# Batch 0 of a fused attention, gated product and routed experts: its scores with tokens on partitions, its first weight product in halves, its steps respaced

**Profiler page.** The page is one execution under the profiler, slowest core; times in us unless marked ns, Lnnn a source line. Parts: engine busy times, 40 slices in busy tenths (PEclk is TensorE's granted clock), DMA queues, the critical chain, the costliest instruction groups (busy, mean ns, idle before and its releaser), DMA issues.

```text
span 1261.7 us, 18516 instructions
## 1 busy us (share of the span) xinstructions
PE 1206.3 (96%) x6597; PEld 1002.2 (79%) x6598; DVE 665.3 (53%) x1227; ACT 529.7 (42%) x962; POOL 457.2 (36%) x512
## 2 busy tenths in 40 slices
PE   5988899999999999999999999999989999999997
PEld 2766687787788787877778889878869788988887
DVE  6545566667657666666663345652462735225221
ACT  4655445544544544545444344241351624114110
POOL 5554333443434434334334446322222322222122
PEclk7999899999999999999999999999989999999999
DMA  6333122321221222222113033551271635111111
GB/s 256 105 104 117 66 68 76 101 73 60 86 76 68 84 75 76 84 75 102 50 34 117 1 104 132 182 176 42 76 258 48 200 140 178 39 50 50 33 46 41
DMA packets 46612, 118.31 MB, mean 94 GB/s; under 512 B 6785, under 2 KB 7041, under 8 KB 46529
## 3 DMA queue, kind: packets, MB, share of 16 engines
q1 hardware_dynamic: 38416, 95.07, 22.2%
q0 software_dynamic: 8128, 22.34, 5.4%
HBM read 99.52 MB, written 19.13 MB: 94 GB/s over the span
## 4 chain that ended last, share of the span: by engine, by line
PE 83%; DVE 7%; ACT 4%; issue 3%; DMA 2%; POOL 1%; DVEq 0%; ACTq 0%; POOLq 0%
PE bank L1244 25%; PE bank L1246 24%; PE bank L1245 24%; PE bank L1239 3%; PE bank L1276 2%; DVE state_w L954 2%; DMA xg<-x_rows,gather_cur 2%; PE bank L1263 2%; DVE attention L893 1%; ACT y_sb L654 1%; PE bank L1293 1%; ACT state_w L654 1%; DVE g_sb L1090 1%; PE bank L1437 1%; ACT weights L654 1%
## 5 line engine op out<-in xcount | busy, mean ns | idle before, releaser
L584 POOL TENSOR_TENSOR glo<-g_sb,ghi 128x512 fp32r<-128x512 f32 (+1 forms) x108 | 133.7, 1238 | 421.5 <-ACT ghi L654 421.3
L1244 PE MATMUL bank<-aT_hi,state_w 128*128 128x512 f32 x384 | 155.7, 405 | 21.5 <-DVE state_w L954 10.8
L1244 PE MATMUL bank<-w_out,ghi 128*128 128x512 f32 x408 | 173.2, 424 | 0.9 <-POOL glo L584 0.9
L1246 PE MATMUL bank<-w_out,glo 128*128 128x512 f32 x408 | 159.8, 392 | 0.0
L1245 PE MATMUL bank<-w_out,ghi 128*128 128x512 f32 x408 | 159.6, 391 | 0.0
L654 ACT ACTIVATE state_w<-bank 64x512 fp32r<-64x512 f32 x192 | 113.9, 593 | 108.7 <-PE bank L1246 106.0
L954 DVE TENSOR_TENSOR state_w<-bank,state_w 64x512 fp32r<-64x512 f32 x192 | 131.9, 687 | 48.3 <-ACT state_w L654 45.0
L1246 PE MATMUL bank<-aT_hi,state_w 128*128 128x512 f32 x384 | 153.0, 398 | 0.0
L1245 PE MATMUL bank<-aT_lo,state_w 128*128 128x512 f32 x384 | 152.6, 397 | 0.0
L540 POOL TENSOR_TENSOR w_lo<-w_raw,w_hi 128x512 fp32r<-128x512 f32 x112 | 149.3, 1356 | 0.8 <-ACT w_hi L654 0.8
L1090 DVE TENSOR_TENSOR g_sb<-bank,a_sb 128x512 f32<-128x512 f32 (+1 forms) x108 | 70.9, 657 | 147.6 <-PE bank L1246 120.4
(11 more groups left out here) (191 smaller groups left out, 2413.1 us busy)
## 6 DMA issues: line engine op xcount, KB each, us to landing
raw<-w SPq DMA_DIRECT2D x30, 1024.0 KB, 6.0
w_raw<-w_ab SPq DMA_DIRECT2D x56, 512.0 KB, 3.6
x_rows<-y_sb SPq DMA_DIRECT2D x34, 256.0 KB
xt_in<-x_t SPq DMA_DIRECT2D x16, 512.0 KB, 3.5
xn_in<-x_n SPq DMA_DIRECT2D x16, 512.0 KB, 3.4
w_out_raw<-w_o POOLq DMA_DIRECT2D x12, 256.0 KB, 3.1
stbd<-st_bd SPq DMA_DIRECT2D x8, 256.0 KB, 3.8
w_spare_raw<-w_ab SPq DMA_DIRECT2D x4, 512.0 KB, 4.3
```

The costliest lines, as they stand in the source:

```text
L584: pool.tensor_tensor(glo[:, f % 2, 0:cols], g_sb[:, 0:cols], ghi[:, f % 2, 0:cols].bitcast(F32), ALU.subtract).then_inc(g_split, 1)
L1244: T.matmul(acc, hi_s, hi_m, start=start, stop=False)
L1246: return T.matmul(acc, lo_s, hi_m, start=False, stop=stop)
```

**Starting point.**

| | us |
|---|---|
| median of 3 runs | 1258.81 |
| lowest, highest | 1258.62, 1260.93 |
| the profiled execution, its own time | 1263.54 |
| its span | 1261.7 |
| batch 0, first product of stage A | 29.41 |
| stage A of step 2 | 45.54 |
| stage A of batch 1, step 0 | 143.10 |
| first product of stage B in that step | 150.12 |

**Reference program.**

```
scores = scale * matmul(x, state.T); a = softmax(scores)          # per batch, head: 512 tokens x 32 states
xread  = matmul(a, state)
a2     = softmax(scale * matmul(state, x.T)); sread = matmul(a2, x)
x = rows of (xread, sread)                     # 8 batches x (512 + 32) rows x 512
x = ((x @ w_a) * (x @ w_b)) @ w_out            # 512 -> 1536 -> 512
e = argmax(x @ w_gate); out = gate * sigmoid(x @ w_output_gate)[e] * (relu(x @ w1[e]) @ w2[e])
```

**Patch.** It touches the start and batch 0 alone; line numbers are new all over, the work from batch 1 on is in the same order.

1. Batch 0's scores for `a` come from PE with tokens on partitions: 8 fp32 products of 128 columns per quadrant (`xt_in` blocks as weights), into banks 0 and 1. DVE `first_scores` takes the maximum and subtracts straight from the bank. After the softmax PE turns `a` into banks 4 and 5 (`first_turn`), which ACT and DVE split. The scores with states on partitions, still needed for a2, move into steps 1 and 2.
2. SW for h = 0, 1 is made in 256-column halves, all first halves ahead of the second ones; stage A of step 0 needs only the first. Its order is changed so that quadrant 0's products go first. Four banks (6, 7, 2, 3) take the halves, none is used twice.
3. PE gets 4 and 5 more empty bf16 products (`keep_warm`) in the start.
4. In odd steps of batch 0 both SW parts stand in "before". `ATTEND[0]`, A2T, SR of batch 0, norm2, the gate constants (`gate_parts`) and loads of w_out blocks 8 to 11 get other steps.

```diff
+OUT_LATE = {7: (8, 9), 8: (10,), 9: (11,)}
...
-        ATTEND = (((5, 6, 7, 7, 8), (9, 10, 11, 11, 11)), ((0, 2, 4, 4, 4), (6, 8, 10, 10, 10)))
+        FIRST_STEPS = {1: ("SC", 0, 0, 0), 2: ("SC", 0, 1, 0), 3: ("A2T", 0, 0, 0), 4: ("SR", 0, 0, 0),
+                       5: ("A2T", 0, 1, 0), 6: ("SR", 0, 1, 0)}
+        ATTEND = (((4, 5, 7, 7, 6), (8, 9, 10, 10, 10)), ((0, 2, 4, 4, 4), (6, 8, 10, 10, 10)))
...
-                (between if n == 0 or f == 9 else behind).append(("SW", n, h, 1))
-            if b == 0 and 0 < f < 5:
-                behind.append((("SR", "A2T")[f % 2], 0, (f - 1) // 2, 0))
+                (before if n == 0 and f % 2 else between if n == 0 or f == 9 else behind).append(("SW", n, h, 1))
+            if b == 0 and f in FIRST_STEPS:
+                behind.append(FIRST_STEPS[f])
...
-        PROLOGUE = [("SC", 0, 0, 0), ("SC", 0, 1, 0)] + [("SW", 0, h, p) for h in range(2) for p in range(2)]
+        HALVES = (slice(0, 256), slice(256, 512))
+
+        def first_bank(h, half, p):
+            return PS[(6, 2)[half] + h][:, HALVES[p]]
...
-            scores(0, 0)
             stw_hi(0)
-            w_hi(0, 0)
-            scores(0, 1)
-            w_hi(0, 1)
-            for p in range(2):
-                sw_hi(0, 0, p)
-            at_hi(0, 0)
+            first_w_hi(0, 0)
+            exp_e(0, 0)
+            first_w_hi(1, 0)
+            exp_e(0, 1)
+            for h in range(2):
+                first_w_hi(h, 1)
+            first_sw_hi(0, 0)
+            first_at_hi(0)
+            first_sw_hi(1, 0)
             w_hi(0, 2)
-            for p in range(2):
-                sw_hi(0, 1, p)
-            at_hi(0, 1)
+            first_at_hi(1)
+            for h in range(2):
+                first_sw_hi(h, 1)
             wo_hi(0)
             w_hi(0, 3)
...
+            def first_scores(n):
+
+                dve.wait_ge(sct_done, n + 1)
+                wait(dve, e_ready, n)
+                s3 = PS[n][:, :].rearrange("p (a b) -> p a b", b=NS)
+                V.tensor_reduce(mx1[:, :], s3, AX.X, ALU.max).then_inc(mx1_done, 1)
+                dve.wait_ge(mx1_done, n + 1)
+                V.tensor_tensor((at_sb1 if n else at_sb)[:, :].rearrange("p (a b) -> p a b", b=NS), s3,
+                                mx1[:, :].unsqueeze(2).to_broadcast([P, 16, NS]), ALU.subtract).then_inc(e_ready, 1)
...
             keep_warm(9)
-            for step in PROLOGUE:
-                misc(step)
+            for n in range(2):
+                pe.wait_ge(xt1_loaded if n else xt_loaded, 16)
+                pe.wait_ge(stbd_loaded, 16)
+                for t in range(4):
+                    for j in range(2):
+                        last = T.matmul(PS[n][:, t * P:(t + 1) * P], (xt_in1 if n else xt_in)[:, j, t * P:(t + 1) * P],
+                                        stbd[:, n, j, :], start=j == 0, stop=j == 1)
+                last.then_inc(sct_done, 1)
...
+            keep_warm(4)
+            first_sw(0, 0)
+            keep_warm(5)
+            first_turn(0)
+            first_sw(1, 0)
+            for h in range(2):
+                first_sw(h, 1)
+            first_turn(1)
```

More of the change, by code:

```diff
@@ L565, in _ @@
             pool.tensor_tensor(swl[:, :, :], sw_raw[:, :, :], swh[:, :, :].bitcast(F32), ALU.subtract).then_inc(stw_split, 1)
-            w_low(0, 0)
-            w_low(0, 1)
-            for f in range(3):
-                load_wo(f)
+            for half in range(2):
+                for h in range(2):
+                    for k in range(2):
+                        pool.wait_ge(whi0_done, 4 * half + 2 * h + k + 1)
+                        pool.tensor_tensor(WL[:, h, k, HALVES[half]], w_raw[:, h, k, HALVES[half]],
+                                           WH[:, h, k, HALVES[half]].bitcast(F32), ALU.subtract).then_inc(wlo0_done, 1)
+                if half == 0:
+                    for f in range(3):
+                        load_wo(f)
             w_low(0, 2)
@@ L670, in scores, with first_at_hi, first_w_hi, first_sw_hi @@
                 nc.scalar.activation(e, e, ACT.Exp, scale=SCALE).then_inc(e_exp, 1)
+            def first_at_hi(n):
+                act.wait_ge(aT_ready, n + 1)
+                copy(aTh[:, 0, n, :], PS[4 + n][:, :]).then_inc(athi_done, 1)
+            def first_w_hi(h, half):
+                act.wait_ge(w_loaded[h], 16)
+                for k in range(2):
+                    copy(WH[:, h, k, HALVES[half]], w_raw[:, h, k, HALVES[half]]).then_inc(whi0_done, 1)
+            def first_sw_hi(h, half):
+                act.wait_ge(sw0_done, 4 * half + 2 * h + 2)
+                for p in range(2):
+                    for rows, dst in sw_places(0, h, p, 0):
+                        copy(dst[rows, HALVES[half]], first_bank(h, half, p)[rows, :]).then_inc(swhi0_done, 1)
             def at_hi(b, n):
@@ L779, in _ @@
                             sw_hi(n, h, p)
+                        elif kind == "SC":
+                            scores(n, h)
                         elif kind == "YT":
@@ L881, in scores @@
                 step = ("SC", b, n, 0)
[L882 removed]
+                e = at_sb
                 quad = 2 * b + n + 1
                 m_wait(dve, step)
[L885 removed]
+                if b:
+                    V.transpose(e[:, :], m_bank(step)[:, :]).then_inc(e_turned, 1)
                 V.tensor_reduce(mx2[:, n:n + 1], m_bank(step)[:, :], AX.X, ALU.max).then_inc(mx2_done, 1)
@@ L1056, in _ @@
             V.memset(basec[:, :], 0.0).then_inc(rank_consts, 1)
-            scores(0, 0)
-            scores(0, 1)
+            first_scores(0)
+            first_scores(1)
             softmax(0, 0)
-            for p in range(2):
-                sw_low(0, 0, p)
             softmax(0, 1)
-            at_low(0, 0)
-            for p in range(2):
-                sw_low(0, 1, p)
-            at_low(0, 1)
+            first_sw_low(0, 0)
+            first_at_low(0)
+            first_sw_low(1, 0)
+            first_at_low(1)
+            for h in range(2):
+                first_sw_low(h, 1)
             def gate_parts():
@@ L1349, in _, with first_sw, first_turn, first_a @@
             keep_warm(9)
-            for step in PROLOGUE:
-                misc(step)
+            for n in range(2):
[6 more added lines that the diff above has]
+                last.then_inc(sct_done, 1)
+            def first_sw(h, half):
+                pe.wait_ge(stw_split, 1)
+                for p in range(2):
+                    pe.wait_ge(wlo0_done, 4 * half + 2 * h + p + 1)
+                    three(first_bank(h, half, p), swh[:, 2 * h + p, :], swl[:, 2 * h + p, :],
+                          WH[:, h, p, HALVES[half]], WL[:, h, p, HALVES[half]], True, True).then_inc(sw0_done, 1)
+            def first_turn(n):
+                pe.wait_ge(const_loaded, 16)
+                pe.wait_ge(a_norm, n + 1)
+                turn(PS[4 + n], at_sb1 if n else at_sb).then_inc(aT_ready, 1)
+            def first_a(q, which, acc):
+                hi, lo = SWT[:, CHUNK[0, 0, 0], 0, q, :], SWT[:, CHUNK[0, 0, 0], 1, q, :]
+                return three(acc[:, :], hi[:, which * P:(which + 1) * P], lo[:, which * P:(which + 1) * P],
+                             aTh[:, 0, q, :], aTl[:, 0, q, :], q == 0, q == 1)
+            keep_warm(4)
[3 more added lines that the diff above has]
+            first_sw(1, 0)
+            for h in range(2):
+                first_sw(h, 1)
+            first_turn(1)
             for b in range(9):
```

86 lines of the change are left out of this document (57 added, 29 removed).

**Outcome.** The kernel now needs 1.7% less time.

| us | before | changed |
|---|---|---|
| median (4 runs each) | 1259.66 | 1237.70 |
| lowest, highest | 1258.62, 1260.93 | 1237.35, 1238.72 |
| the profiled execution, its span | 1263.54, 1261.7 | 1238.72, 1237.0 |
| stage A of step 0 | 29.41 | 19.53 |
| stage A of step 2 | 45.54 | 35.66 |

The ratio is 0.9827, 95% interval 0.981 to 0.9844: 22.0 us faster, where 23.4 were forecast (1235.4). Up to stage B of batch 1's first step the two traces differ by 24.4 us: 9.9 in the start (45.54 to 35.66), 14.5 in the loop (104.58 to 90.04 us). Behind that point they take 1111.6 and 1111.3 us.

What follows compares the result with a forecast made beforehand. DVE was taken to bound the start, PE's waits and half rate after them batch 0's loop. Gains of 7.3 and 16.1 us, together 23.4, gave 1240.1 profiled and, 0.4% below, median 1235.4; 8-in-10 range 1229 to 1248.

Steps and rivals of the forecast that it cites:

- The start: Up to stage A of step 2: that point at 38.2 us, 7.3 us earlier, bounds 4 to 9.
- the record of a scoring product: PE in the start: 0.21 us per record, 16 records and 3.4 us per quadrant, between bounds 0.11 and twice that.
- The rival that the start gains nothing: Start: dearer scoring, or DVE held by POOL, takes its whole gain; 1242.7 us, chance 0.10.
- DVE's two softmaxes: DVE in the start: from sum to normalised 3.0 us each, done at 16.8 and 19.8 us.
- The chain that I gave ACT: ACT's copies in the start: `a_sb` at 28 us, ACT pacing steps 0 and 1 to 36.3.
- The loop: Batch 0, stage A of step 2 to stage B of batch 1's step 0: 16.1 us less than 104.6.
- Idle time that goes: PE in batch 0's loop: waits in steps 4, 6, 10, 12, for a2T and one of 0.5 vanish, 12.3 us.
- Moved work: Added to batch 0's loop: SC(0, 1), 1.3 us, and A2T(0, 0), 0.4 us.
- Half rate that goes: PE products in step 2 and after three stalls in batch 0's loop return to full rate, 7.6 us.
- New waits: Small stalls in batch 0's loop: step 9's subtractions 0.6, SR(0, 1) 0.6, SW(0, 9, 1) 0.7, SR(1, 1) 0.2; sum 2.1 us.
- Stalls change places: Batch 0's loop: three waits of 2.5 us return, each with 1.5 us of half rate; 1247 us, chance 0.17.
- Slower: Batch 0: PE's clock stays at 0.50 from step 1 to 11, costing 62 us; 1297 us, chance 0.04.

Runs made afterwards that it cites:

- before_again: The kernel before, unchanged, profiled a second time; its loop took 101.5 us, the first trace's 104.6.
- full_width: The changed kernel with SW for h = 0, 1 in whole 512-column products into four banks, not halves; median 1239.59 us.
- scoring_twice: The changed kernel with each of the start's 16 fp32 scoring products done twice; median 1238.81 us.
- gates_late: The changed kernel with DVE's gate constants back in step 11 instead of step 8; median 1235.49 us.
- states_scored: The changed kernel with only the start's scoring undone: states on partitions again, turned by DVE in blocks; median 1242.74 us.

**Why the prediction was right, and where its terms were off.**

**The sum.** 23.4 us against 24.4 in the traces and 22.0 in the medians. The sum is partly luck: the start came out 2.6 us better than forecast and the loop 1.6 worse. The time forecast for the profiled execution was 1.4 us too long (1240.1 for 1238.72), the median 2.3 too short. The step from one to the other failed: I took the first execution's distance to its median (0.4%) over to the changed kernel. That distance is in part half rate after waits, which before_again shows to come and go (3.1 us of its loop), and the change takes those waits away; the rest of it is not explained. Its own profiled execution is 0.08% above its median.

**The start: 7.3 forecast, 9.9 measured, beyond my bound of 9.** The mis-sized term is the record of a scoring product, 0.21 us, measured 0.12 to 0.13: 32 in 4.05 us on PE, and quadrant 1's 16 weight loads in 1.86 us on PEld:

```profile
7.23 1.86 PEld L1420 LDWEIGHTS bank<-stbd,xt_in 128*128 128x128 f32 x16 [0.17 <-DMA xt_in<-x_t]
```

I took the 0.43 us between 512-column records for half rate. Only the first of the eight was slow (5.08 to 5.98); the others, at 0.43 to 0.53, had the full clock. The clock column by itself doesn't show that:

```profile
1.26 4.02 PE L1251 MATMUL bank<-warm 128*128 128x512 bf16 x9 [1.26 <-DVE warm L1054]
3.00:8.00 5.00, 5.00 (x12) 1.88 (x11) 0.53 (x1) 0.00 (x0) 0.00 (x0) 1.00 0.96 351
```

```profile
9.12 1.03 PE L1316 MATMUL bank<-warm 128*128 128x512 bf16 x4
```

It says 1.00 from 3 us on, yet the empty bf16 products, of which the last run there, start 0.43 us apart, and those at 9 us in the changed kernel 0.22: the trace has no clock record ahead of 5.88 us, and the view shows 1.00 where there is none. What shows it is one kind of product at both rates. In full_width the first scoring records of 128 columns start 0.21 us apart and from 7.2 us on 0.11 apart (7 records in the 1.2 us from 5.9 on, 13 in the 1.2 us from 7.2 on). So 0.21 was the right price at half rate, and the wrong step was to take half rate for the whole scoring. In the changed kernel the clock was up at 4.1 us, ahead of the first record at 5.24; that is the execution's luck as well, for full_width has the same nine products ahead.

A record of a true fp32 product costs twice an fp32r product of the same width at the same clock. The changed kernel shows it as step 1 ends, with four records from 34.35 and the product after the next one at 36.29:

```profile
34.35 1.88 PE L1328 MATMUL bank<-xt_in,stbd 128*128 128x512 f32 x4
35.66 0.79 PE L1309 MATMUL bank<-aT_hi,state_w 128*128 128x512 f32 x1
36.29 0.40 PE L1310 MATMUL bank<-aT_lo,state_w 128*128 128x512 f32 x1
```

36.29 less 34.35 less one product of 0.23 is 1.71 us, 0.43 for each record. Two records a product, each twice as long, are four passes. The Trainium skill, FP8 and Floating Point Precision, TensorE Precision Notes, names four, and the trace agrees. My sentence that four passes would make 6.8 us a quadrant was wrong in itself: 0.21 us a record at the lower clock already held them (3.4 us). The rival that the start gains nothing rested on that, or on DVE held by POOL.

scoring_twice shows that the step behind it failed more: of 3.5 us on the scoring, 1.0 to 2.1 reach step 2, where I let all of it through. DVE's two softmaxes were mis-sized too: 6.0 us forecast, 4.2 measured (10.70 to 14.86), their multiplications at 0.85 and 0.97 us. Neither sets the end. The chain that I gave ACT was right in kind (it sets steps 0 and 1) and 2.7 us late: `a_sb` at 25.32 for 28. PE's turning of quadrant 1, which stands behind all SW halves, came at 18.82 and not at 22.4, and behind it ACT's eight copies of 0.40 us began at 20.41. From `a_sb` to step 2 it is 10.3 us for 10.2. (And DVE did not work without a pause before: it waited 1.13 us for ACT ahead of 18.13.)

**The loop: 16.1 forecast, 14.5 measured.** Idle time that goes: 12.3, all gone. Moved work: 1.7 forecast, 2.6 measured. I priced SC(0, 1) at the 1.32 us between two starts, but the product behind it is recorded 0.4 us early, while the last record still runs; the four records cost 1.71 us, by the sum above. A2T(0, 0) costs 0.46, and 0.4 of SC(0, 0) falls behind the first product of step 2. Half rate that goes: 7.6 forecast; 14.5 less 12.3 plus 2.6 plus 3.25 leaves 8.1 for this pair of traces, and the clock of the loop before, 0.92 in the mean of 104.6 us, gives about 8 as well. Against before_again it would be 5.0 (a loop of 101.46 at 0.95). New waits: 2.1 forecast, 3.25 measured: 1.23 for 0.6 at step 10 (gates_late shows the cause), 1.00 for 0.6 at SR(0, 1), 0.24 for 0.7 at SW(0, 9, 1), and 0.78 at 117.47 in place of 0.2 at SR(1, 1), which wasn't in the walk.

**Which edit did it.** The prediction walked the lists with all edits in place and gave no edit a share. The runs do: the attention's places 9.9 us of the loop, of these 2.1 for `aT_lo` a step earlier at full clock and 4.8 where the clock falls behind its wait (it was forecast as the end of the largest wait, 3.99); the odd steps' rule 1.0, though I had spent my longest walk on it; the gate constants in step 8 cost 0.9; the empty products bring nothing.

**The signs.** Right: batch 1 at 121.67 (near 122), stage B at 125.70 (near 127), no wait above 1.23, clock 1.00 from 30 to 170 us, no wait for w_out. Wrong, to the good side: stage A of step 0 at 19.53 (22.5 to 24.5), of step 2 at 35.66 (38).

**The rivals.** "Stalls change places" would have needed three waits of 2.5 us; the largest is 1.23. "Slower" would have needed half rate through batch 0; it is there from 18 to 21 us only; with the new start it never lasts longer than some 10 us (states_scored, 18 to 28). (Before, it was back 6 us behind the stall of 3.99, not 3 to 5.)

**The port pair.** The Trainium skill, SBUF — State Buffer, Terms, says of the port pair that DVE and POOL share that it is held for the full instruction and that the loser blocks. I read that as a whole POOL instruction on top. The traces agree with it as a wait for the rest of the one that is running, on either side: DVE's multiplication at 11.92 took 0.85 us for 0.69 beside a POOL piece that ran from 11.49 to 12.22, and POOL's next piece, at 12.18, took 1.18 for 0.73. Before, the multiplication at 14.84 took 1.42 beside a POOL piece from 14.45 to 15.70, and POOL's next one 1.73 for 1.25. (DVE lost 0.16 where 0.30 of the running piece were left, and 0.73 where it was 0.86.)

**What to carry to other kernels.**

Before a product's spacing is read as half rate, find the same product at a known rate: the type of the product can double it as well, and the clock column shows 1.00 where the trace has no record yet. Count a stall's idle time as sure and its half rate as a chance, and don't sum the gains of two edits that each take away the same slow stretches. Where a chain's head gets cheaper, ask which other engine's list ends last: here 3.5 us on the head were 1.0 to 2.1 at the end. Compare a place in one trace with the same place in others that differ only behind it, before 1 us there is called an effect.
